# A list of tokens by expert block, built by one-hot matmuls on chip instead of DRAM scatters

## What was changed

The list is no longer kept in DRAM. With a token's place `dest` split into a slot (its low seven bits) and a block, the index table is a sum over tokens of one-hot(slot) x one-hot(block) x token number, so twelve matmuls of 128x128 by 128x24 that add up in PSUM. What changes:

- removed: the DRAM tensor, its fill, the twelve scatters, the reload, the tables behind `pick`, and the one matmul by `pick`;
- added for each group on VectorE, behind the group's other work: slot, rest of the place, token number less slot, and the slot one-hot `slot_hot` (128 x 4 x 128);
- added on VectorE behind the expert ranks: the first block of each expert, each token's block, and `block_hot` (128 x 12 x 24);
- the index step stands in the middle of VectorE's table work and waits there for the matmuls; it adds to PSUM an `empty_base` (N + slot), so that unused slots point to the empty row;
- the first two gathers read their column of `idx` in place; the later ones copy it out as before.

```diff
         if m == 2:
-            sp.wait_ge(list_filled, 1)
-            sp.dma_start(token_list.rearrange("(c s) o -> c (s o)", s=PART), no_token[0:COLS, :]) \
-              .then_inc(x_stored, 16)
+            sp.wait_ge(before_filled, 1)
...
-            sp.wait_ge(list_scattered, 16 * TILES)
-            sp.dma_start(list_sb[0:COLS, :], token_list.rearrange("(c s) o -> c (s o)", s=PART)) \
-              .then_inc(list_loaded, 16)
...
-            pool.wait_ge(x_stored, 16 * (TILES + 2))
-            for m in range(TILES):
-                pool.wait_ge(dest_ready, m // GROUP + 1)
-                pool.indirect_dma_start(out=token_list,
-                                        out_offset=bass.IndirectOffsetOnAxis(ap=dest[:, m:m + 1], axis=0),
-                                        in_=token_iota[:, m:m + 1], in_offset=None).then_inc(list_scattered, 16)
...
+            pool.wait_ge(x_stored, 16 * (TILES + 1))
             pool.wait_ge(idx_ready, 1)
-            gather_x(0, 0, 1)
-            gather_x(1, 1, 2)
+            for c in range(2):
+                gather_rows(c, idx[:, c:c + 1])
...
+                link(dve.tensor_scalar(slot_i[:, ms], dest[:, ms], PART - 1, None, ALU.bitwise_and))
+                link(dve.tensor_copy(slot_f[:, ms], slot_i[:, ms]))
+                hot = [PART, GROUP, PART]
+                dve.tensor_tensor(first_slot[:, ms], dest_f[:, ms], slot_f[:, ms], ALU.subtract)
+                dve.tensor_tensor(token_rel[:, ms], token_iota[:, ms], slot_f[:, ms], ALU.subtract)
+                dve.tensor_tensor(slot_hot[:, ms, :], slot_iota[:, :].unsqueeze(1).to_broadcast(hot),
+                                  slot_f[:, ms].unsqueeze(2).to_broadcast(hot), ALU.is_equal).then_inc(slots_hot, 1)
...
+            link(dve.tensor_tensor(sq_b, sq_a, by_e, ALU.mult))
+            link(dve.tensor_reduce(cbeg[:, :], sq_b, AX.X, ALU.add))
+            link(dve.scalar_tensor_tensor(out=offs[:, :], in0=e_iota[:, :], scalar=float(TILES), in1=cbeg[:, :],
+                                          op0=ALU.mult, op1=ALU.subtract))
+            link(dve.scalar_tensor_tensor(out=work[:, :, :], in0=onehot[:, :, :], scalar=float(PART),
+                                          in1=offs[:, :].unsqueeze(1).to_broadcast(tok), op0=ALU.mult, op1=ALU.mult))
+            link(dve.tensor_reduce(block_off[:, :], work[:, :, :], AX.X, ALU.add))
+            link(dve.tensor_tensor(block_off[:, :], first_slot[:, :], block_off[:, :], ALU.subtract))
+            t24 = [PART, TILES, 24]
+            link(dve.tensor_tensor(block_eq[:, :, :], b128_iota[:, :].unsqueeze(1).to_broadcast(t24),
+                                   block_off[:, :].unsqueeze(2).to_broadcast(t24), ALU.is_equal))
+            dve.tensor_tensor(block_hot[:, :, :], block_eq[:, :, :], token_rel[:, :].unsqueeze(2).to_broadcast(t24),
+                              ALU.mult).then_inc(blocks_hot, 1)
...
+            dve.wait_ge(list_made, 1)
+            dve.tensor_scalar(idx[:, :], ps[:, 0, 0:24], empty_base[:, 0:1], None, ALU.add).then_inc(idx_ready, 1)
...
-            dve.wait_ge(list_picked, 1)
-            dve.tensor_copy(idx[:, :], ps[:, 0, 0:24]).then_inc(idx_ready, 1)
...
-            pe.wait_ge(pick_ready, 1)
-            pe.wait_ge(list_loaded, 16)
-            pe.matmul(ps[:, 0, 0:24], list_sb[0:COLS, :], pick[0:COLS, :], start=True, stop=True) \
-              .then_inc(list_picked, 1)
+            pe.wait_ge(slots_hot, TILES // GROUP)
+            pe.wait_ge(blocks_hot, 1)
+            for m in range(TILES):
+                last = pe.matmul(ps[:, 0, 0:24], slot_hot[:, m, :], block_hot[:, m, :], start=(m == 0),
+                                 stop=(m == TILES - 1))
+            last.then_inc(list_made, 1)
```

More of the change, by code:

```diff
@@ L46, in attention_moe_moe @@
     PAIRS = (MAXB + 1) // 2
-    COLS = E * TILES + 1
     WSZ = 8192
@@ L88, in attention_moe_moe @@
         b_iota = take("b_iota", [PART, 24])
-        p_iota = take("p_iota", [PART, 1])
+        b128_iota = take("b128_iota", [PART, 24])
+        empty_base = take("empty_base", [PART, 1])
+        slot_iota = take("slot_iota", [PART, PART])
         token_iota = take("token_iota", [PART, TILES])
@@ L121, in attention_moe_moe @@
         col = take("col", [PART, 24])
-        inside = take("inside", [PART, 24])
-        pick = take("pick", [PART, 24])
         idx = take("idx", [PART, 24], i32)
@@ L137, in attention_moe_moe @@
         dest = take("dest", [PART, TILES], i32)
+        slot_i = take("slot_i", [PART, TILES], i32)
+        slot_f = take("slot_f", [PART, TILES])
+        first_slot = take("first_slot", [PART, TILES])
+        block_off = take("block_off", [PART, TILES])
+        token_rel = take("token_rel", [PART, TILES])
         mix = take("mix", [PART, TILES + 1, E + 1])
@@ L187, in attention_moe_moe @@
         zero = take("zero", [PART, DM])
-        no_token = take("no_token", [PART, PART])
-        assert cursor[0] <= R0 + 152 * KB, cursor[0]
+        assert cursor[0] <= R0 + 136 * KB, cursor[0]
         xTg = at("xTg", [PART, 2, KD, GROUP * PART], f32, V_ALL)
@@ L541, in _ @@
             pool.memset(zero[:, :], 0.0)
[L542 to L544 removed]
+            pool.memset(before[:, :], 1.0).then_inc(before_filled, 1)
+            pool.wait_ge(before_filled, 1)
             pool.affine_select(out=before[:, :], in_=before[:, :], compare_op=ALU.is_ge, fill=0.0, base=-1,
@@ L1164, in _ @@
                                    key[:, :].unsqueeze(2).to_broadcast(sq), ALU.is_gt))
-            link(dve.tensor_reduce(rank[:, :], sq_a, AX.X, ALU.add))
+            dve.tensor_reduce(rank[:, :], sq_a, AX.X, ALU.add)
+            link(dve.tensor_tensor(sq_b, sq_a, by_e, ALU.mult))
[11 more added lines that the diff above has]
+                              ALU.mult).then_inc(blocks_hot, 1)
             link(dve.tensor_tensor(sq_a, rank_e, by_x, ALU.is_equal))
@@ L1181, in _ @@
+            link(dve.tensor_tensor(sq_a, sq_a, by_e, ALU.mult))
+            link(dve.tensor_reduce(cend[:, :], sq_a, AX.X, ALU.add))
+            dve.wait_ge(list_made, 1)
+            dve.tensor_scalar(idx[:, :], ps[:, 0, 0:24], empty_base[:, 0:1], None, ALU.add).then_inc(idx_ready, 1)
             be = [PART, 24, E]
             blk = b_iota[:, :].unsqueeze(2).to_broadcast(be)
-            dve.tensor_tensor(cmp_a[:, :, :], cend[:, :].unsqueeze(1).to_broadcast(be), blk, ALU.is_le)
-            dve.scalar_tensor_tensor(out=offs[:, :], in0=tab_f[:, TAB_U:TAB_U + E], scalar=float(TILES),
-                                     in1=cbeg[:, :], op0=ALU.mult, op1=ALU.subtract)
@@ L1186, in _ @@
-            link(dve.tensor_tensor(cmp_b[:, :, :], cbeg[:, :].unsqueeze(1).to_broadcast(be), blk, ALU.is_le))
-            link(dve.tensor_tensor(cmp_b[:, :, :], cmp_b[:, :, :], cmp_a[:, :, :], ALU.subtract))
-            link(dve.tensor_reduce(inside[:, :], cmp_b[:, :, :], AX.X, ALU.add))
-            link(dve.tensor_tensor(cmp_b[:, :, :], cmp_b[:, :, :], offs[:, :].unsqueeze(1).to_broadcast(be), ALU.mult))
-            dve.tensor_reduce(col[:, :], cmp_b[:, :, :], AX.X, ALU.add)
-            link(dve.scalar_tensor_tensor(out=inside[:, :], in0=b_iota[:, :], scalar=float(-E * TILES),
-                                          in1=inside[:, :], op0=ALU.add, op1=ALU.mult))
@@ L1194, in _ @@
-            link(dve.scalar_tensor_tensor(out=col[:, :], in0=col[:, :], scalar=float(E * TILES), in1=inside[:, :],
-                                          op0=ALU.add, op1=ALU.add))
-            dve.tensor_scalar(pick[:, :], col[:, :], p_iota[:, 0:1], None, ALU.is_equal).then_inc(pick_ready, 1)
-            link(dve.tensor_scalar(used[:, 0:1], tab_f[:, TAB_M:TAB_M + 1], -1.0, None, ALU.add))
+            dve.tensor_scalar(used[:, 0:1], tab_f[:, TAB_M:TAB_M + 1], -1.0, None, ALU.add)
+            link(dve.tensor_tensor(cmp_a[:, :, :], cend[:, :].unsqueeze(1).to_broadcast(be), blk, ALU.is_le))
```

49 lines of the change are left out of this document (22 added, 27 removed).

## What the kernel has to compute

```python
x = attention(q, k, v, n_sink=4, window=128)        # 8 heads of 64, causal window plus sinks
# first mixture layer: each token goes to one of 8 experts
logits = x @ w_gate + modality_bias[modality_id]
e_idx = argmax(logits, axis=1)
gate_w = softmax(logits)[arange(N), e_idx]
for e in range(E):
    mask = e_idx == e
    out[mask] = gate_w[mask, None] * (relu(x[mask] @ w1[e]) @ w2[e])
# second mixture layer: every token through all 8 experts
P = exp(x @ w_gate2 - max); 8 x (P /= row sums; P /= column sums; P *= N / E)
out = sum over e of P[:, e:e+1] * (relu(x @ w1[e]) @ w2[e])
```

## Where the time went without the edit

| what | us |
|---|---|
| median of 3 runs (lowest to highest) | 1487.86 (1487.76 to 1490.2) |
| profiled execution, first to last instruction (its own time is not listed apart) | 1487.7 |
| TensorE busy | 1403.9 (94%) |
| VectorE busy | 512.7 (34%) |
| ScalarE busy | 355.9 (24%) |
| GpSimd busy | 248.7 (17%) |
| mean granted TensorE clock | 0.977 |

### Profiler output for the unedited kernel

How to read it: one execution, slowest core, us unless ns; L and a number is a source line. 1 busy time by engine, 2 the same in 40 slices (tenths; PEclk the granted TensorE clock), 3 DMA queues, 4 the chain that set the end, 5 groups by cost and what they waited for, 6 DMA issues and landing times.

```text
span 1487.7 us, 18347 instructions
## 1 busy us (share of the span) xinstructions
PE 1403.9 (94%) x6807; PEld 1165.0 (78%) x6808; DVE 512.7 (34%) x923; ACT 355.9 (24%) x627; POOL 248.7 (17%) x270
## 2 busy tenths in 40 slices
PE   5999629999688999999999999999999999999999
PEld 4899318888567888888888888888888888888887
DVE  7887434242255222222222222222222222222222
ACT  4787224242221121111112111111211111121110
POOL 2121341222411120211112021111202111120200
PEclk9999959999889999999999999999999999999999
DMA  5351455121220010100001010000001010000001
GB/s 104 79 113 50 66 137 210 42 99 42 87 90 29 29 31 26 57 29 29 28 28 29 27 56 25 32 28 28 28 28 56 16 40 28 28 28 28 1 15 71
DMA packets 71031, 74.37 MB, mean 50 GB/s; under 512 B 43026, under 2 KB 43220, under 8 KB 70996
## 3 DMA queue, kind: packets, MB, share of 16 engines
q1 hardware_dynamic: 64996, 65.45, 15.2%
q0 software_dynamic: 2960, 8.40, 1.7%
q10 hardware_dynamic: 3040, 0.06, 0.1%
HBM read 63.35 MB, written 10.54 MB: 50 GB/s over the span
## 4 chain that ended last, share of the span: by engine, by line
PE 90%; DVE 3%; issue 3%; DMA 2%; POOL 1%; ACT 0%; POOLq 0%; SPq 0%; DVEq 0%
PE ps L1751 35%; PE ps L1721 34%; PE ps L1618 6%; PE ps L1640 5%; PE ps L1453 2%; PE ps L1412 1%; PE ps L1382 1%; DMA token_list<-token_iota,dest 1%; PE ps L1627 1%; PE ps L1447 1%; PE ps L1367 1%; PE ps L1557 1%; PE ps L1395 1%; POOL wsplit L684 1%; DMA v_all<-in_v_dram 1%
## 5 line engine op out<-in xcount | busy, mean ns | idle before, releaser
L1721 PE MATMUL ps<-x_hi,wsplit 128*128 128x512 f32 x1536 | 485.0, 391 | 1.4 <-DVE x_lo L1273 1.4
L1751 PE MATMUL ps<-wsplit,h_hi 128*128 128x512 f32 x1536 | 474.2, 390 | 0.0
L1721 PEld LDWEIGHTS ps<-x_hi,wsplit 128*128 128x128 f32 x1536 | 289.5, 188 | 61.8 <-DVE x_lo L1273 1.8
L1751 PEld LDWEIGHTS ps<-wsplit,h_hi 128*128 128x128 f32 x1536 | 288.8, 188 | 59.9
L861 ACT ACTIVATE h_hi<-ps 128x512 fp32r<-128x512 f32 x192 | 114.8, 598 | 867.0 <-PE ps L1721 867.0
L1721 PE MATMUL ps<-x_lo,wsplit 128*128 128x512 f32 x768 | 299.9, 391 | 0.0
L1751 PE MATMUL ps<-wsplit,h_lo 128*128 128x512 f32 x768 | 299.3, 390 | 0.0
L684 POOL TENSOR_TENSOR wsplit<-stage,wsplit 128x2048 fp32r<-128x2048 f32 x32 | 147.1, 4597 | 819.8 <-ACT wsplit L857 819.8
L1296 DVE SCALAR_TENSOR_TENSOR h_lo<-ps,h_hi 128x512 fp32r<-128x512 f32 x192 | 132.7, 691 | 406.1 <-ACT h_hi L861 405.9
L1338 DVE SCALAR_TENSOR_TENSOR acc<-ps,mix,acc 128x512 f32<-128x512 f32 x192 | 143.9, 751 | 347.9 <-PE ps L1751 347.9
L1721 PEld LDWEIGHTS ps<-x_lo,wsplit 128*128 128x128 f32 x768 | 144.8, 189 | 29.8
(11 more groups left out here) (236 smaller groups left out, 957.4 us busy)
## 6 DMA issues: line engine op xcount, KB each, us to landing
stage<-in_moe_w_dram SPq DMA_DIRECT2D x40, 1024.0 KB, 5.2
first_raw<-in_moe_w_dram SPq DMA_DIRECT2D x4, 1024.0 KB, 26.8
q_raw<-in_q_dram SPq DMA_DIRECT2D x12, 256.0 KB, 3.2
k_raw<-in_k_dram SPq DMA_DIRECT2D x12, 256.0 KB, 4.0
v_all<-in_v_dram SPq DMA_DIRECT2D x12, 256.0 KB, 4.3
x_rows_dram<-x_rows SPq DMA_DIRECT2D x12, 256.0 KB
y_rows<-y_rows_dram SPq DMA_DIRECT2D x12, 256.0 KB, 5.3
out_dram<-acc SPq DMA_DIRECT2D x12, 256.0 KB, 2.0
```

The source lines that it names most:

```text
L1721: last = pe.matmul(ps[:, f, :], w_part[:, ws], x_part[:, kc, toks], start=(kc == 0 and n == 0), stop=(kc == KD - 1 and n == 2))
L1751: last = pe.matmul(ps[:, 4 + t, :], h_part[:, s % 2, kc, ts], w_part[:, ks], start=(kc == 0 and n == 0), stop=(kc == 3 and n == 2))
```

## Timing with the edit

The changed kernel takes **1473.09 us** (median of 4 runs, 1471.05 to 1475.87); the kernel before takes 1487.81 beside it (median of 4, 1484.87 to 1490.2). The ratio is 0.99, with a 95% interval of 0.9886 to 0.9914: faster by 1.0%, with an interval clear of 1. The forecast was 1473.0. The profiled execution took 1474.07 us with a span of 1472.3.

What follows compares the result with a forecast made beforehand. TensorE was taken as the bound, movable only where it idles before the first mixture product. List at 194.5 plus VectorE's 7.1 starts the product at 201.6 against 216.51: 1487.9 - 14.9 = 1473.0 us, range 1467 to 1479.5.

Steps and rivals of the forecast that it cites:

- TensorE's block behind the first product just shifts: After the first mixture layer's first product, every stage keeps its old length; the 14.9 us shows as a plain shift.
- Loads land as the next expert's do: Without scatters, the four weight chunks land sooner: chunk 0 at 175.5 us, the last at about 184.
- 4.3 us for GpSimd's split in the middle of the chain: GpSimd's split of chunk 0 stops VectorE's list chain for almost its whole length: 4.3 us, bounds 0 and 4.5.
- 0.3 for the third prefix at the low clock: VectorE waits 0.3 us more for TensorE's third prefix, which now comes where the clock is 0.50.
- The small steps: New list work: one-hot steps of two groups 2.6 us, block one-hot steps 2.4, twelve matmuls 2.6.
- From the list to the product: Two parallel paths after the list: tokens 5.8 us, VectorE's table and splits 7.1; VectorE decides, product at 201.6.
- rival 3: After the list, VectorE's long splits hold up the gathers; 2.7 us lost, 1475.7 us; chance 0.12.
- worse form of rival 1: Weight loads stay slow and gathers among them land as slowly as scatters; 4.1 us gained, 1483.8 us; chance 0.05.
- Rival 1: Weight loads ahead of the first product are slow without the scatters too; 9.8 us gained, 1478.1 us; chance 0.13.
- rival 2: GpSimd's split of chunk 0 does not stop VectorE's list chain; 4.3 us more gained, 1468.7 us; chance 0.17.
- rival 4: TensorE's clock stays low around the first product for 36 us longer; 1491.0 us, a loss from there; chance 0.03.

Runs made afterwards that it cites:

- scatters_back: The changed kernel with the twelve scatters issued again on GpSimd as dead work that nothing reads; 1477.40 us, ratio 0.9932 to the kernel before.
- loads_behind: The kernel before, with the four weight loads issued only when all scatters have landed; 1491.34 us in one run, against 1490.61 beside it.
- splits_wait: The changed kernel with VectorE's splits of chunks 1 and 2 held until both first gathers are issued; 1471.88 us, ratio 0.9875 to the kernel before.
- copied_columns: The changed kernel with only the first two gathers reading a copied index column again; 1477.70 us, ratio 0.9930 to the kernel before.
- after_again: The changed kernel run again with no edit; 1475.23 us, ratio 0.9912 to the kernel before.

## Afterwards

### Why the prediction came out right, step by step

- **TensorE's block behind the first product just shifts: right.** 1271.2 us to the end before, 1270.6 now, 1268.6 to 1271.2 over all traces.
- **Loads land as the next expert's do: right, and shown.** Chunk 0 was there by 175.15 (forecast 175.5), the last chunk by 183.42 (forecast 184). That the scatters had held them is shown by scatters_back and loads_behind.
- **4.3 us for GpSimd's split in the middle of the chain: right, and shown.** L1104 took 4.46 instead of 0.19, and with the split away the index step came 4.3 earlier. The one row of the second mixture layer gave this price to a tenth.
- **0.3 for the third prefix at the low clock:** VectorE waited 1.15 at L1113 instead of 0.72, 0.4 more.
- **The small steps: right.** 2.6 forecast for the one-hot steps of two groups, 2.3 measured, 1.16 of it in the third (185.43 to 186.59); 2.4 for the block steps, 2.44 now (188.03 to the end of L1178 at 190.47); 2.6 for twelve matmuls at the low clock, 2.71 now.
- Together: the list was forecast 30.5 us behind the logits step (194.5 - 163.97) and came 30.7 behind it (193.67 - 162.93).
- **From the list to the product: wrong in who decides.** The forecast had 5.8 us for the tokens and 7.1 for VectorE. VectorE's took 6.95 (its token split ends at 200.62). The tokens' took 8.1. The failed step is "An issue starts 0.1 after the list, the second 1.3 later (about 1.0 each, and 0.3 between); the gather lands 3.33 after its start". The first started 0.9 after it (194.57), beside VectorE's table steps, and the second took 2.31, beside the chunk splits, and landed after 4.62. That is 0.8 + 1.3 more, nearly all of the 2.3 by which this path was short, and the tokens came last. It is the mechanism of rival 3, at about 1 us instead of the 2.7 given to it. Rows 8 were misread: the issue at 217.49 was 0.29 older than the split beside it. The first gather of the changed kernel (194.57) is likewise older than the split at 195.19 and keeps its 1.12; an issue that starts behind the split, as the second does (195.99), takes 2.31. splits_wait shows the hold for the second gather. The issue ends with the split, not after a fixed time: 0.83 to 0.85 us behind the end of the split that it met, in all seven traces with a held issue, with one split or two in a row. The 0.8 before the first gather is not explained. splits_wait did not remove it, and the kernel before has the same pause ahead of its first scatter (0.85 behind L1133, issue 1.12) but only 0.27 ahead of its fifth, with small VectorE steps beside both. So the table steps are not shown to be the cause.
- The hold was for one split and not for both, as rival 3 had it: the issue ended at 198.30, the second split at 199.68. It is shown for splits of 2.28 us in fp32 with both operands in SBUF (2.31 against 0.96 for an issue). The Trainium skill, "SBUF — State Buffer", section "SBUF: two separate sides", says of a VectorE operation in a two-port performance mode that it keeps GpSimd from writing descriptors. Of a VectorE operation with two SBUF inputs it says only that it locks the port pair against a GpSimd operation that reads SBUF. So its warning does not name this case as plainly as the prediction had it ("exactly this"); which port the gather's issue waited for, the traces do not show.
- In the worse form of rival 1 the second gather is "issued at 196.9", but the terms of the sum put it at 194.5 + 0.1 + 1.3 = 195.9. That rival's time would be 1 us lower, 1482.8. It did not come, and nothing else rests on it.
- **The total of 1473.0 is closer than its parts.** The distance was forecast at 37.6 and measured at 38.8, 1.2 longer; the attention stage ended 1.04 earlier in this trace, which was luck, as far as the spread of that step tells. A fair statement is: 13.75 us gained where 14.9 were forecast, and a median that hit closer than that.
- Rival 1 (loads slow by themselves), rival 2 (no stop) and rival 4 (the clock stays low) did not come. The clock was at 0.50, its 1.2 GHz level, through the new wait as through the old, and 0.92 on average already from 205 to 210; the first product took 7.63 against 7.40.

Where the 13.75 us came from: using the list in place is worth about 2.5 of it (copied_columns), the loads freed from the scatters 3.3 net (scatters_back). The remaining 8 are what the direct route saves beyond that: the landing of the last scatter, of which 5.9 us were the loads' doing (loads_behind), the reload and the pick, less what the new steps cost. These shares were measured one at a time and on different kernels; that they add up was not tried.

### What to carry to other kernels

Small scattered DMA writes cost twice: their own landing (7 us for 512 bytes here, with other scatters in flight) and the large loads that share the time with them (26.8 instead of 9 us); a table small enough for a one-hot matmul on an idle TensorE avoids both. When a chain moves ahead in time, look at what it now meets: here a GpSimd subtraction that was harmless before, and vector splits that ran into the issue of a gather where they had run into GpSimd's copies. And when stages before the edit wander by more than the edit is worth, measure from the last common point in each trace.

### What the runs showed of the hardware that was not expected

- The end of the attention stage, in a stage that the edits leave alone but for one small fill, came anywhere from 159.73 to 165.13 us, and in three traces of one and the same kernel from 162.67 to 165.07. It goes with TensorE's granted clock in that stage, read in windows of 2 us from 16 to 160 us. In the two traces with the earliest step, scatters_back (159.73) and splits_wait (160.02), the clock is 1.00 throughout. Each of the other ten has one or two stretches at or near 0.50: the kernel before at 56 to 60, the changed kernel at 30 to 36 and 54 to 60 (162.93), after_again at 156 to 160 (165.07). Why an execution gets one or another, the runs do not show.
- Twelve scatters of 128 single words: 7.3 us to land with no loads beside them, 13.1 and 13.7 beside 4 MB of loads, which themselves went from 8.9 to 25.8 and 26.8.
- A fp32 subtraction on VectorE with two operands in SBUF draws a GpSimd gather issue from 0.96 to 2.31 us, and GpSimd's small copies from 0.2 to 2.2; GpSimd's subtraction draws a 0.19 us VectorE step to 4.46. A reduction with one operand and a step that reads PSUM ran beside GpSimd's at their usual 0.19 (after_again).
